# Scores and outputs of an attention unit: the pooled outputs moved ahead of the scores

**Profiler page.** How to read it: one execution, slowest core, us unless ns; L and a number is a source line. 1 busy time by engine, 2 the same in 40 slices (tenths; PEclk the granted TensorE clock), 3 DMA queues, 4 the chain that set the end, 5 groups by cost and what they waited for, 6 DMA issues and landing times.

```text
span 500.6 us, 10568 instructions
## 1 busy us (share of the span) xinstructions
PE 486.8 (97%) x4260; PEld 431.9 (86%) x4260; DVE 231.2 (46%) x469; ACT 204.3 (41%) x434; POOL 118.7 (24%) x188
## 2 busy tenths in 40 slices
PE   7789999999999999999999999999999999999997
PEld 6578888988988988889889889898998898999996
DVE  4755878454553534434625435345155253222221
ACT  3778366654623424625424534244254241211111
POOL 5899614223303203033032022021020210000000
PEclk9989999999999999999999999999999999999999
DMA  8993083132330230530301301101121000100001
GB/s 262 295 368 109 1 310 110 47 92 96 98 106 13 95 106 0 169 104 3 106 8 49 118 1 54 58 1 56 43 77 56 6 17 2 54 10 1 0 1 63
DMA packets 22704, 39.61 MB, mean 79 GB/s; under 512 B 2688, under 2 KB 8576, under 8 KB 22656
## 3 DMA queue, kind: packets, MB, share of 16 engines
q1 hardware_dynamic: 22656, 38.94, 24.3%
HBM read 34.21 MB, written 4.72 MB: 78 GB/s over the span
## 4 chain that ended last, share of the span: by engine, by line
PE 89%; DMA 4%; SPq 2%; POOL 2%; ACT 1%; issue 1%; DVE 0%; ACTq 0%; POOLq 0%
PE banks L685 39%; PE banks L700 39%; PE banks L645 3%; PE banks L632 2%; PE banks L570 2%; PE banks L603 2%; DMA w_out_raw<-in_w_out 2%; PE banks L614 1%; DMA v_in<-in_v 1%; PE banks L585 1%; SPq L318 1%; DMA k_t<-in_k 1%; SPq L330 1%; POOL v_half L450 1%; POOL v_pool L450 0%
## 5 line engine op out<-in xcount | busy, mean ns | idle before, releaser
L920 DVE CAST g_high<-banks 128x384 fp32r<-128x384 f32 x96 | 53.3, 556 | 172.7 <-PE banks L700 128.5
L685 PE MATMUL banks<-x_high,w_in_high 128*128 128x384 f32 x384 | 130.6, 340 | 2.0 <-DVE g_low L922 2.0
L685 PE MATMUL banks<-x_high,w_in_low 128*128 128x384 f32 x384 | 129.4, 337 | 0.0
L685 PE MATMUL banks<-x_low,w_in_high 128*128 128x384 f32 x384 | 128.9, 336 | 0.0
L1114 ACT ACTIVATE banks<-banks 128x384 f32<-128x384 f32 x96 | 45.4, 476 | 202.3 <-PE banks L685 202.1
L700 PE MATMUL banks<-w_out_high,g_high 128*128 128x512 f32 x288 | 115.2, 400 | 0.0
L700 PE MATMUL banks<-w_out_high,g_low 128*128 128x512 f32 x288 | 113.5, 394 | 0.0
L700 PE MATMUL banks<-w_out_low,g_high 128*128 128x512 f32 x288 | 113.1, 393 | 0.0
L459 POOL TENSOR_TENSOR prob<-prob,small 128x432 f32<-128x432 f32 x24 | 22.6, 941 | 260.3 <-DVE small L884 260.3
L685 PEld LDWEIGHTS banks<-x_high,w_in_high 128*128 128x128 f32 x384 | 72.2, 188 | 6.1 <-DVE g_low L922 2.8
L685 PEld LDWEIGHTS banks<-x_low,w_in_high 128*128 128x128 f32 x384 | 72.1, 188 | 2.9
(11 more groups left out here) (70 smaller groups left out, 470.9 us busy)
## 6 DMA issues: line engine op xcount, KB each, us to landing
v_win<-in_v_win SPq DMA_DIRECT2D x24, 256.0 KB, 2.9
v_in<-in_v SPq DMA_DIRECT2D x32, 160.0 KB, 4.0
k_t<-in_k SPq DMA_DIRECT2D x16, 290.0 KB, 3.6
q_t<-in_q SPq DMA_DIRECT2D x24, 192.0 KB, 3.3
out<-stage SPq DMA_DIRECT2D x17, 256.0 KB, 2.3
k_win<-in_k_win SPq DMA_DIRECT2D x20, 216.0 KB, 3.4
w_out_raw<-in_w_out SPq DMA_DIRECT2D x16, 256.0 KB, 5.9
w_in_raw<-in_w_in SPq DMA_DIRECT2D x16, 256.0 KB, 9.6
```

The source lines that it names most:

```text
L685: last = nc.tensor.matmul(hidden[:, g % HB, 0:TB], w, x[:, k, cols], start=(k == 0 and i == 0), stop=(k == KT - 1 and i == 2))
L920: nc.vector.tensor_copy(g_high[:, g % GB], x).then_inc(g_rounded, 1)
```

**Starting point.**

- median of 3 runs: 503.96 us (502.68 to 504.9)
- the profiled execution's own time: 502.42 us
- its span: 500.6 us
- granted TensorE clock, mean over the span: 0.996
- PE busy: 486.8 us (97%)
- PEld busy: 431.9 us (86%)
- DVE, ACT, POOL busy: 231.2, 204.3, 118.7 us
- chain that ended last: PE 89%, of which L685 39% and L700 39%

**Computes.**

```python
def attention(q, k, v):                      # q, k, v: 4 x 8 heads x 576 x 64
    q_d, k_d, v_d = (mean over groups of 4 positions of q, k, v)
    out_up = repeat(softmax(q_d @ k_d.T / 8) @ v_d, 4)          # pooled attention
    mask = abs(pos[:, None] - pos[None, :]) < 4                 # band attention
    out_local = softmax(where(mask, q @ k.T / 8, -1e9)) @ v
    return out_up + out_local
x = attention(...) as 2304 tokens x 512
h = x @ w_in                                 # 512 x 2048
g = h * tanh(log(1 + exp(h)))
return g @ w_out                             # 2048 x 512
```

**Patch.**

`outputs(n)` is cut into `pooled_outputs(n)` and `window_outputs(n)`. In each of the 19 stretches with scores of unit n and outputs of unit n-1 the order was band scores, pooled scores, pooled outputs, window outputs; now it is pooled outputs, pooled scores, band scores, window outputs. No matmul is added, removed or changed in shape, and no other engine's program is touched. The four stretches written out by hand (units 5 to 8) are changed alike; one of them is shown.

```diff
--- before.py
+++ after.py
@@ -616,10 +616,8 @@
                                                        ident[0:GR, 0:GR])
                     last.then_inc(pooled_turned, 1)
 
-                def outputs(n):
-                    s, b = work(n), x_out(n)
-                    v_win = inp(n)["v_win"]
-                    pe.wait_ge(v_win_loaded[buffer(n)], 16 * times(n))
+                def pooled_outputs(n):
+                    s = work(n)
                     pe.wait_ge(prob_copied, 2 * n + 2)
                     if 1 <= n < AHEAD:
                         pe.wait_ge(x_split, n)
@@ -634,6 +632,12 @@
                                     v_pool[:, half, place_of, kh, D * h:D * (h + 1)],
                                     s["prob_pool_t"][:, h, kh, tiles].rearrange("p t (r g) -> p t r g", r=2),
                                     start=(kh == 0), stop=(kh == 1))
+
+                def window_outputs(n):
+                    s, b = work(n), x_out(n)
+                    v_win = inp(n)["v_win"]
+                    pe.wait_ge(v_win_loaded[buffer(n)], 16 * times(n))
+                    pe.wait_ge(prob_copied, 2 * n + 2)
                     if AHEAD <= n < UNITS - 1:
                         pe.wait_ge(pooled_scored, n + 2)
                     for tp in range(TP):
@@ -647,6 +651,16 @@
                                         v_win[keys, at:at + D], s["prob_t"][keys, TP * h + tp, c],
                                         start=True, stop=True)
                     last.then_inc(out_ready, 1)
+
+                def outputs(n):
+                    pooled_outputs(n)
+                    window_outputs(n)
+
+                def scores_and_outputs(n):
+                    pooled_outputs(n - 1)
+                    pooled_scores(n)
+                    band_scores(n)
+                    window_outputs(n - 1)
 
                 def keep_busy(count, place=hidden[:, 1, 0:P]):
                     pe.wait_ge(zeroed, 3)
@@ -752,9 +766,7 @@
                 second_product(0, 3)
                 first_product(0, 5)
                 first_product(0, 6)
-                band_scores(5)
-                pooled_scores(5)
-                outputs(4)
+                scores_and_outputs(5)
                 first_product(0, 7)
                 first_product(0, 8)
                 second_product(0, 4)
...
@@ -785,17 +793,14 @@
                 turn_band(7)
                 turn_pooled(7)
                 first_product(0, 15)
-                band_scores(8)
-                pooled_scores(8)
-                outputs(7)
+                scores_and_outputs(8)
                 second_product(0, 13)
                 second_product(0, 14)
 
                 def burst(h):
                     if h in SCORES_AT:
-                        band_scores(SCORES_AT[h])
-                        pooled_scores(SCORES_AT[h])
-                    if h in OUTPUTS_AT:
+                        scores_and_outputs(SCORES_AT[h])
+                    elif h in OUTPUTS_AT:
                         outputs(OUTPUTS_AT[h])
                     if h in TURNS_AT:
                         turn_band(TURNS_AT[h])
```

More of the change, by code:

```diff
@@ L766, in _ @@
                 second_product(0, 7)
-                band_scores(6)
-                pooled_scores(6)
-                outputs(5)
+                scores_and_outputs(6)
                 second_product(0, 8)
@@ L777, in _ @@
                 first_product(0, 13)
-                band_scores(7)
-                pooled_scores(7)
-                outputs(6)
+                scores_and_outputs(7)
                 first_product(0, 14)
```

**After the run.** New time over old: 0.9934, so faster.

The changed kernel takes 501.12 us (median of 8 runs, 499.7 to 502.0), the kernel before 503.98 us (8 runs, 502.68 to 507.15). The ratio is 0.9934, 95% interval 0.991 to 0.9958: 3.3 us less by the ratio, 2.9 us by the medians. The forecast was 499.5 us.

A forecast was written before the change was run, and what follows sets the result against it. TensorE was taken to bound the kernel where the change acts. Savings of 0.09 and 0.17 us, 0.26 us times 19 stretches, gave 4.9 us, taken as 4.5: 499.5 us, range 497.0 to 502.4.

The forecast's parts named there:

- two savings that made up the forecast: Per stretch: 0.09 us from an earlier start behind the last product, 0.17 us ahead of the pooled outputs; together 0.26 us.
- TensorE bounds these stretches, and what is saved there comes off the end: In the stretches of scores and outputs, TensorE waits for no other engine; a tenth saved there is a tenth off the end.
- The wait behind the product goes, 0.09 us a stretch: After the last product, the first piece starts 0.18 us after that product's start instead of 0.27, saving 0.09 us.
- The wait of 0.20 us between scores and pooled outputs goes, worth 0.17 us: Idle weight loads ahead of each pooled output stretch, 0.20 us, go almost whole; 0.17 us was taken as saved.
- The change from pooled outputs to the matmuls of half height costs no more than before: After the pooled outputs, the crossing to matmuls of 64 or 54 rows stays and is cheap, 0.05 us.
- Nothing new is waited for: At the pooled outputs, now first: they need the same copies that the scores already waited for, so no wait is added.
- The way to the other side: Pooled outputs behind a product wait on pooled v or lose load overlap: 0.25 us more each stretch, 506 us.

**Why the prediction was right in its direction and too large in its size.**

The prediction was 499.5 us, 4.5 us less; measured were 501.12 us, 2.9 us less than the kernel before (ratio 0.9934, 0.991 to 0.9958).

**Main cause.** The scores of a unit no longer stand directly ahead of the pooled outputs of the unit before, so that one costly change between two kinds of matmul falls away in each of the 19 stretches. With the scores ahead of the pooled outputs, in either order of the two kinds of scores, a stretch took 2.64 us; with the pooled outputs first it took 2.51 us. That is 0.13 us, and 19 times 0.13 is 2.5 us. Exchanging the two kinds of scores without moving the pooled outputs left the time where it was (ratio 0.9984, 0.9956 to 1.0012): the band scores then took 0.48 us ahead of the pooled outputs, and 0.38 us in the changed kernel ahead of the window outputs. What differs at that place is the number of rows, 64 against 72, while the columns of weights are at most 64 on both sides. That it is the rows was not tested by itself: no run kept scores ahead of pooled outputs with the rows made alike.

**Luck in the size.** Of the two savings that made up the forecast, one did not come at all and the other came smaller. The forecast had 0.09 us a stretch for the first, which measured nothing, and 0.17 for the second, which measured 0.13. So the direction rests on the second alone, and the time lies near the forecast because that one was the larger.

**TensorE bounds these stretches, and what is saved there comes off the end: right.** The changed kernel and six variants moved their stretch sums and their times alike: 18 stretches 2.3 us shorter and the time 2.9 us shorter in the changed kernel, 4.7 us longer in both where all band scores stood ahead of the pooled scores. Only in the stretch near 80 us did TensorE wait for ScalarE, 0.68 us in the profiled execution of the kernel before and none in that of the changed one.

**The wait behind the product goes, 0.09 us a stretch: this step failed, and the saving was nothing.** The prediction counted only how many rows of the array a matmul uses, and took pooled outputs with 72 rows for the same setting as a product with 128. But they use 64 columns of weights, the product 128. They started 0.27 us after the last product matmul, as the band scores had, with the same 0.25 us of idle loads. With the first pooled outputs widened to 128 columns, and 72 rows as before, the idle time was gone and they started after 0.18 us. The transposes that the prediction took as its model of no wait load all 128 columns too, so they could not tell rows from columns. The trace of the kernel before held the case itself: the outputs of the last unit stand alone behind a product there, and their pooled outputs already started 0.27 us after it.

```profile
416.64 0.34 PE L685 MATMUL banks<-x_high,w_in_low 128*128 128x384 f32 x1
416.91 0.56 PE L632 MATMUL banks<-prob_pool_t,v_pool 72*64 72x96 f32 x8
```

The Trainium skill, page "TensorEngine Tiling (Array Packing)", Tiling Modes, lists 128x64 as a configuration of its own beside 128x128, and says that changing the mode, not just the tile, drains the engine. By that rule the old order has four changes and the new one three, not two; the trace agrees behind the product, with 0.27 us at 64 columns and 0.18 us at 128.

**The wait of 0.20 us between scores and pooled outputs goes, worth 0.17 us: right in kind, mis-sized.** The idle mark went, but what came off was 0.13 us: pooled scores 0.37 to 0.29 us, band scores 0.41 to 0.38, window outputs 0.62 to 0.59, with 0.01 given back by the pooled outputs. Idle time of the weight loads is not matmul time: the loads also wait 0.25 us where the matmuls are late by only 0.09, and with only the scores exchanged no idle time of the loads is marked where 0.10 us were lost. The sum was 0.26 us times 19; it should have been 0.13 times 19.

**The change from pooled outputs to the matmuls of half height costs no more than before: right.** The pooled outputs took 0.64 us ahead of pooled scores and 0.63 ahead of window outputs. The prediction also called this change cheap, 0.05 us; as it stands in every order, no run shows its own cost.

**Nothing new is waited for: right, by a margin that the prediction did not look at.** The window outputs wait for the pooled scores to be reported done, and the change moved the pooled scores nearer to them. Where they had to wait, they started 0.62 us after the pooled scores had started; 0.67 us lie between in the changed kernel. With all band scores moved ahead of the pooled scores the window outputs ran into this wait, 0.18 us of idle matmul time in each stretch, and the kernel was 4.7 us slower than before the change (508.69 us against 504.04, ratio 1.0093).

**The way to the other side**, pooled outputs that wait for pooled values of v or lose the overlap of their load and cost 0.25 us more: half of it came true. The overlap is lost, but the band scores had lost it in the same place, so it cost nothing new. No wait for v showed.

**The size of the whole.** The stretches give 2.5 us. The changed kernel's seven runs at a granted clock of 0.993 have a median of 501.28 us, and eleven runs of the kernel before at the same clock, made beside the experiments on three chips, 503.78 us: also 2.5 us. The rest of the distance between 2.5 and the 3.3 us of the ratio lies within the interval, and nothing here shows a further cause. The profiled execution of the changed kernel had the half clock for 6.8 us instead of 3.4 and reached its first stretch 3.05 us later, but no cost of the moved wait for `v_win` shows: with it moved alone the ratio was 1.0001 (0.9972 to 1.003), and with it put back the changed kernel kept its gain (0.994, 0.9908 to 0.9971). What sets the length of the half clock from run to run was not found.

**What to carry to other kernels.**

When small matmuls stand between large ones, write down for each both its rows and its columns of weights, and mark the places where either passes 64 (64 to 72 rows here, 128 to 64 columns). Order the pieces so that these places are few, and take the cost of each from matmul starts (0.09 us behind the product here, 0.08 to 0.10 us from scores to pooled outputs), not from the idle time of the weight loads. Before two pieces on one engine are moved closer together, look for a semaphore between them that the engine raises itself: the band scores between them, 0.38 us, were all that hid it here.

**What was not expected of the hardware.**

- A wait of TensorE on its own matmuls' semaphore let the next matmul start 0.61 to 0.62 us after the first start of the 8 short matmuls waited for, which cost 0.29 to 0.30 us when nothing was waited for.
- Pooled outputs with 128 columns of weights instead of 64 in four of eight matmuls took 0.98 us instead of 0.49: 0.12 us more for each, where transposes with 128 columns pass at 0.11 us apiece in all. How much of it is the wide load and how much the change of width inside the piece was not separated.
- The mean granted clock of one and the same kernel ran from 0.98 to 1.0 over its runs on three chips, and the time with it: for the kernel before, 502.21 us is the median of 19 runs at 0.997, 503.78 us of 11 at 0.993, 504.5 us of 9 at 0.99 and 507.2 us of 2 at 0.983. That spread is larger than the effect of this change, so a single profiled execution of each (spans 1.1 us apart) would have told less than half of it.
